# Batch 0 of an attention and two MLPs as a separate straight-line program with its own buffers

## What was changed

Batch 0 no longer goes through the slots that the other batches use; every engine has a program of its own for it. All loads of batch 0 (k, q, v) are issued at the start with a buffer for each, which overlay the parts of w_hi and w_lo that are filled late; then the first four weight blocks and the first loads of batch 1. TensorE sums the 8 keys of a group by 8 accumulated matmuls with the identity, for each of two heads, where GpSimd added and TensorE transposed once; GpSimd goes on pooling v. Scores of unit u+1 are issued ahead of the value product of unit u-2 and the turning of the probabilities of unit u-1. Probabilities have three buffers. The first 512 tokens of the result are written straight into the chunk's input xc, and only the last 64 tokens go to DRAM. The first two blocks of w_lo are formed by GpSimd, the last unit's probabilities are scaled by VectorE, and the first hidden matmuls are placed between the last units. Nothing is issued to TensorE to fill its gaps.

```diff
+        with (nc.sbuf_tensor("skip_lo", [P, NF // 2, 2 * DM], F32),
+              nc.sbuf_tensor("first_kv", [SP_, 2 * KD, 2, POOL * D], F32) as first_kv,
+              nc.sbuf_tensor("skip_hi", [P, NF // 2, 2 * DM], F32),
+              nc.sbuf_tensor("first_q", [QT, KD, 2 * NJ, 2, D], F32) as first_q,
+              nc.sbuf_tensor("first_p", [QT, 3, GRP * SP_], F32) as first_p):
+            pass
+        w_lo = sb("w_lo", [P, NF, 2 * DM], F32R)
...
+        def first_q_bank(u):
+            return bank_a if u % 2 else ps_h[:, 0, :]
+
+        def first_score_bank(u):
+            return bank_b if u % 2 else ps_h[:, 1, :]
+
+        first_k, first_v = first_kv[:, 0:KD], first_kv[:, KD:2 * KD]
+
+        def first_tail(hp):
+            return xo_hl[:, 1, :, hp * (S - CHUNK):(hp + 1) * (S - CHUNK)]
...
+            def first_load_k(hp):
+                sp.dma_start(first_k[:, hp], k_v[0, hp]).then_inc(k_first[hp], DMA)
+
+            def first_load_v(hp):
+                sp.dma_start(first_v[:, hp], v_v[0, hp]).then_inc(v_first[hp], DMA)
+
+            def first_load_q(hp):
+                for a in range(2):
+                    sp.dma_start(first_q[:, hp, :, a, :], q_pair[0, hp, :, :, a, :]).then_inc(q_first[hp], DMA)
+
+            def first_store_x(hp):
+                sp.wait_ge(x_split, 2 * hp + 2)
+                sp.dma_start(xs_v[hp, :, :, CHUNK:S], first_tail(hp).bitcast(F32)).then_inc(x_stored[1], DMA)
...
-            first = At(0)
-            attention_loads(first)
-            for s in range(SLOTS):
-                attention_slot(first, s)
-                if 4 <= s < 12 and s % 2 == 0:
-                    load_w((s - 4) // 2, w_in, w_out, (s - 4) // 2)
-                load_x_slot(first, 0, s)
-
+            first_load_k(0)
+            first_load_q(0)
+            first_load_v(0)
+            first_load_k(1)
+            first_load_q(1)
+            first_load_v(1)
+            first_load_k(2)
+            first_load_q(2)
+            first_load_k(3)
+            first_load_q(3)
+            first_load_v(2)
+            first_load_v(3)
+            for n in range(4):
+                load_w(n, w_in, w_out, n)
             attention_loads(At(1))
+            for hp in range(KD):
+                first_store_x(hp)
...
+            def first_add_v(hp, i):
+                raw = first_v[:, hp]
+                width = POOL * D >> i + 1
+                if i == 0:
+                    pool.wait_ge(v_first[hp], DMA)
+                else:
+                    pool.wait_ge(first_add, 2 * hp + i)
+                if i == 2:
+                    if hp >= 2:
+                        pool.wait_ge(pv_ready, 2 * (hp - 1))
+                    nc.gpsimd.tensor_tensor(v_sum[:, hp % 2], raw[:, :, 0:width], raw[:, :, width:2 * width],
+                                            ALU.add).then_inc(first_v_pooled, 1)
+                else:
+                    nc.gpsimd.tensor_tensor(raw[:, :, 0:width], raw[:, :, 0:width], raw[:, :, width:2 * width],
+                                            ALU.add).then_inc(first_add, 1)
+
+            def first_scale(u):
+                pool.wait_ge(recip_done, u + 1)
+                nc.gpsimd.tensor_tensor(groups(first_p[:, u % 3]), groups(first_p[:, u % 3]), row_stat(u % 2, 3),
+                                        ALU.mult).then_inc(first_probs, 1)
+
+            def first_w_lo(n):
+                pool.wait_ge(w_hi_done, n + 1)
+                nc.gpsimd.tensor_tensor(w_lo[:, n, :], stage[:, n, :], w_hi[:, n, :].bitcast(F32),
+                                        ALU.subtract).then_inc(w_first, 1)
...
-            for s in range(SLOTS):
-                attention_slot(At(0), s)
+            for hp in range(2):
+                for i in range(3):
+                    first_add_v(hp, i)
+            first_scale(0)
+            first_add_v(2, 0)
+            first_scale(1)
+            first_add_v(2, 1)
+            first_scale(2)
+            first_add_v(2, 2)
+            first_add_v(3, 0)
+            first_scale(3)
+            first_add_v(3, 1)
+            first_scale(4)
+            first_add_v(3, 2)
+            first_scale(5)
+            first_w_lo(0)
+            first_scale(6)
+            first_w_lo(1)
...
+            def first_x_hi(u):
+                act.wait_ge(pv_ready, u + 1)
+                pv = ps_y[:, 2 + u % 2, :]
+                if u % 2 == 0:
+                    nc.scalar.copy(xc[:, 0, 0, u // 2, 0:HALF], pv[:, 0:HALF]).then_inc(x_hi_done, 1)
+                else:
+                    nc.scalar.copy(xc[:, 0, 0, u // 2, HALF:CHUNK], pv[:, 0:CHUNK - HALF])
+                    nc.scalar.copy(first_tail(u // 2)[:, 0], pv[:, CHUNK - HALF:HALF]).then_inc(x_hi_done, 1)
...
-                attention_slot(At(0), s)
-            split_w(0)
-            split_w(1)
-            attention_slot(At(0), SLOTS - 1)
-            split_w(2)
+            act.wait_ge(zeroed, 1)
+            nc.scalar.activation(warm_exp[:], half_bias[:], ACT.Exp)
+            act.wait_ge(consts_ready, 1)
+            first_copy_q(0)
+            first_copy_q(1)
+            for u in range(NU):
+                if u >= 2:
+                    first_copy_p(u - 2)
+                first_exp(u)
+                if u + 2 < NU:
+                    first_copy_q(u + 2)
+                if u >= 2:
+                    first_x_hi(u - 2)
+                if u >= 5:
+                    split_w(u - 5)
+            for u in (NU - 2, NU - 1):
+                first_copy_p(u)
+                first_x_hi(u)
...
+            def last_scale():
+                u = NU - 1
+                dve.wait_ge(recip_done, u + 1)
+                nc.vector.tensor_tensor(groups(first_p[:, u % 3]), groups(first_p[:, u % 3]), row_stat(u % 2, 3),
+                                        ALU.mult).then_inc(last_probs, 1)
...
+            def first_x_lo(u):
+                dve.wait_ge(x_hi_done, u + 1)
+                pv = ps_y[:, 2 + u % 2, :]
+                if u % 2 == 0:
+                    nc.vector.tensor_tensor(xc[:, 0, 1, u // 2, 0:HALF], pv[:, 0:HALF],
+                                            xc[:, 0, 0, u // 2, 0:HALF].bitcast(F32),
+                                            ALU.subtract).then_inc(x_split, 1)
...
-            for s in range(SLOTS - 1):
-                attention_slot(At(0), s)
-            split_w(0)
-            split_w(1)
-            attention_slot(At(0), SLOTS - 1)
+            for u in range(NU):
+                first_shift(u)
+                if u >= 1:
+                    first_sums(u - 1)
+                if u >= 2:
+                    first_x_lo(u - 2)
+            first_sums(NU - 1)
+            last_scale()
+            first_x_lo(NU - 2)
             split_w(2)
+            first_x_lo(NU - 1)
...
+            def first_turn_q(u):
+                bank = first_q_bank(u)
+                if u % 2 == 0:
+                    pe.wait_ge(k_first[u // 2], DMA)
+                    for e in range(POOL):
+                        for a in range(2):
+                            mm = nc.tensor.matmul(bank[a * D:(a + 1) * D, HALF:HALF + SP_],
+                                                  first_k[:, u // 2, a, e * D:(e + 1) * D], ident[0:SP_, 0:SP_],
+                                                  start=(e == 0), stop=(e == POOL - 1))
+                    mm.then_inc(k_turned, 1)
+                    pe.wait_ge(q_first[u // 2], 2 * DMA)
+                for j in range(NJ):
+                    mm = nc.tensor.transpose(bank[:, j * QT:(j + 1) * QT],
+                                             first_q[:, u // 2, u % 2 * NJ + j].rearrange("p a d -> p (a d)"),
+                                             ident[0:QT, 0:QT])
+                mm.then_inc(q_turned, 1)
+
+            def first_scores(u):
+                pe.wait_ge(q_copied, u + 1)
+                pe.wait_ge(k_copied, 2 * (u // 2 + 1))
+                if u >= 2:
+                    pe.wait_ge(shifted, u - 1)
+                for j in range(NJ):
+                    mm = nc.tensor.matmul(first_score_bank(u)[0:QT, j * 2 * SP_:(j + 1) * 2 * SP_],
+                                          q_t[:, j * QT:(j + 1) * QT], k_bd[:], start=True, stop=True)
+                mm.then_inc(scores_ready, 1)
+
+            def first_turn_p(u):
+                if u == NU - 1:
+                    pe.wait_ge(last_probs, 1)
+                else:
+                    pe.wait_ge(first_probs, u + 1)
+                if u:
+                    pe.wait_ge(p_copied, u)
+                for a in range(2):
+                    for j in range(NJ):
+                        mm = nc.tensor.transpose(ps_y[0:SP_, a, j * QT:(j + 1) * QT],
+                                                 first_p[:, u % 3, (2 * j + a) * SP_:(2 * j + a + 1) * SP_],
+                                                 ident[0:QT, 0:QT])
+                mm.then_inc(probs_turned, 1)
+
+            def first_pv(u):
+                pe.wait_ge(p_copied, u + 1)
```

(73 more changed lines are left out.)

160 lines of the change are left out of this document (88 added, 72 removed).

## The program it belongs to

```python
# attention: q, k, v are 8 batches x 8 heads x 576 x 64
k_p = k.reshape(B, H, S // 8, 8, D).mean(axis=3)
v_p = v.reshape(B, H, S // 8, 8, D).mean(axis=3)
scores = (1 / sqrt(D)) * q @ k_p^T
attn = exp(scores - max(scores)); attn = attn / (sum(attn) + 1e-9)
x = attn @ v_p                                # to 4608 tokens x 512
h = maximum(x @ w_in, 0); x = (h * h) @ w_out # 512 -> 2048 -> 512
h = x @ w_in2                                 # second MLP
g = where(h >= 1, h, where(h <= -1, 0, (h + 1) ** 2 / 4))
out = g @ w_out2
```

## Baseline

| | us |
|---|---|
| median of 3 runs | 1787.77 (1787.12 to 1789.12) |
| the profiled execution | 1784.99 |
| its span | 1783.2 |
| TensorE (PE) busy | 1750.7, 98% of the span |
| VectorE (DVE) busy | 761.4, 43% |
| ScalarE (ACT) busy | 551.2, 31% |
| GpSimd (POOL) busy | 235.8, 13% |
| share of the chain that ended last on TensorE | 95% |

### One profiled run, no edit

One profiled execution on the slowest core, in us unless ns is written; L12 is line 12 of the kernel. 1 busy time (PEld: TensorE's weight loads), 2 busy tenths in 40 slices (PEclk: granted clock), 3 DMA queues, 4 the chain that ended last, 5 costly groups with the idle time before them and its releaser, 6 DMA issues.

```text
span 1783.2 us, 21965 instructions
## 1 busy us (share of the span) xinstructions
PE 1750.7 (98%) x8160; PEld 1412.3 (79%) x8160; DVE 761.4 (43%) x1208; ACT 551.2 (31%) x965; POOL 235.8 (13%) x264
## 2 busy tenths in 40 slices
PE   6899999999999999999999999999999999999999
PEld 4577778777777777778888788888888888888887
DVE  4564444434344443442235434343434343434343
ACT  3444333333333333332224322222222222222222
POOL 5342312313132232320000000000000000000000
PEclk8899999999999999999999999999999999999999
DMA  6454314242242322323025302020101020201000
GB/s 180 133 153 149 91 54 129 74 128 75 70 123 74 122 86 71 119 64 119 1 95 165 119 1 71 1 71 0 71 0 71 0 71 0 71 0 71 0 24 24
DMA packets 122436, 131.03 MB, mean 73 GB/s; under 512 B 44032, under 2 KB 76800, under 8 KB 122368
## 3 DMA queue, kind: packets, MB, share of 16 engines
q1 hardware_dynamic: 122368, 130.05, 23.3%
HBM read 82.84 MB, written 47.19 MB: 73 GB/s over the span
## 4 chain that ended last, share of the span: by engine, by line
PE 95%; DVE 2%; DMA 1%; ACT 1%; POOL 1%; issue 0%; SPq 0%; ACTq 0%; POOLq 0%
PE ps_h L715 44%; PE ps_y L737 44%; PE ps_a L657 2%; PE ps_a L684 2%; PE ps_a L700 2%; PE ps_a L672 1%; DVE sq_f L563 1%; DMA attn_out_hl<-xo_hl 1%; POOL kv_raw L392 0%; DVE probs L543 0%; DVE stat L541 0%; ACT act_f L462 0%; DMA kv_raw<-in_v 0%; DVE w_lo L532 0%; DMA xc<-attn_out_hl 0%
## 5 line engine op out<-in xcount | busy, mean ns | idle before, releaser
L715 PE MATMUL ps_h<-xc,w_hi 128*128 128x512 f32 x2304 | 721.4, 394 | 3.1 <-DMA xc<-attn_out_hl 2.1
L715 PEld LDWEIGHTS ps_h<-xc,w_hi 128*128 128x128 f32 x2304 | 426.5, 188 | 98.5 <-issue 11.7
L715 PE MATMUL ps_h<-xc,w_lo 128*128 128x512 f32 x1152 | 450.3, 391 | 0.0
L737 PE MATMUL ps_y<-w_hi,g_hl 128*128 128x512 f32 x1152 | 378.3, 389 | 3.1 <-DVE stage L587 2.2
L737 PE MATMUL ps_y<-g_hl,w_hi 128*128 128x512 f32 x1152 | 367.3, 400 | 2.6 <-DVE g_hl L567 2.6
L563 DVE TENSOR_TENSOR sq_f<-act_f 128x512 f32<-128x512 f32 x144 | 112.3, 780 | 421.5 <-ACT act_f L462 421.5
L737 PEld LDWEIGHTS ps_y<-g_hl,w_hi 128*128 128x128 f32 x1152 | 210.2, 188 | 58.6 <-issue 15.6
L737 PEld LDWEIGHTS ps_y<-w_hi,g_hl 128*128 128x128 f32 x1152 | 216.3, 188 | 49.0 <-DVE stage L587 2.6
L715 PEld LDWEIGHTS ps_h<-xc,w_lo 128*128 128x128 f32 x1152 | 216.5, 188 | 46.9
L469 ACT ACTIVATE act_f<-act_f,half_bias 128x512 f32<-128x512 f32 x144 | 104.1, 723 | 478.5 <-DVE act_f L574 478.5
L737 PE MATMUL ps_y<-g_hl,w_lo 128*128 128x512 f32 x576 | 226.5, 393 | 0.0
(11 more groups left out here) (52 smaller groups left out, 905.7 us busy)
## 6 DMA issues: line engine op xcount, KB each, us to landing
attn_out_hl<-xo_hl SPq DMA_DIRECT2D x64, 288.0 KB, 2.3
xc<-attn_out_hl SPq DMA_DIRECT2D x36, 512.0 KB, 3.9
mlp_out_hl<-stage SPq DMA_DIRECT2D x36, 512.0 KB, 4.3
xc<-mlp_out_hl SPq DMA_DIRECT2D x36, 512.0 KB, 5.9
kv_raw<-in_k SPq DMA_DIRECT2D x32, 288.0 KB
q_raw<-in_q SPq DMA_DIRECT2D x128, 72.0 KB, 2.0
kv_raw<-in_v SPq DMA_DIRECT2D x32, 288.0 KB
out<-stage SPq DMA_DIRECT2D x36, 256.0 KB, 2.1
```

What stands on the lines that cost most here:

```text
L715: mm = nc.tensor.matmul(ps_h[:, f % 2, :], left[:, f, kd * P:(kd + 1) * P], xc[:, buf, right, kd, :], start=(kd == 0 and n == 0), stop=(kd ...
L737: mm = nc.tensor.matmul(ps_y[:, m, :], left, right, start=(f == 0 and n == 0), stop=(f == NF - 1 and n == 2))
```

## Expected

From the MLP's first output matmul on, TensorE was taken as the bound, so its start counts: 6 us (round trip), 5 (loads) and 1 (clock beyond pooling) make 12, from 62.96 to near 51 us; forecast 1776 us, range 1767 to 1786.

## On the chip

Run time stayed within half a per cent, down by 0.44%.

The changed kernel takes 1779.09 us (median of 6 runs, 1777.56 to 1780.49), beside 1786.9 us for the kernel before (6 runs, 1784.52 to 1789.12). The ratio is 0.9956 with a 95% interval of 0.9943 to 0.9968: some 7.8 us faster. The profiled execution took 1779.8 us, with a span of 1778.0 us.

A forecast was written before the change was run, and what follows sets the result against it.

The forecast's parts named there:

- the first term: End of batch 0: dropping the last store to DRAM and its reading back, 2.21 and 4.01 us, saves some 6 us.
- the term of the clock: TensorE in batch 0: low clock some 20 us, then mostly high; this covers the pooling of k and about 1 us more.
- The end is set by when the first output matmul starts: MLP onward: TensorE-bound and unchanged, so each microsecond taken before that matmul, at 62.96 us before, comes off the total.
- The loads issued at once: Batch 0: no load waits for a buffer, so the 7.96 us behind one store can go; counted as 5 us.
- The pooling of k on TensorE: Batch 0, added work: 4.4 us a pair of heads, about 2.5 if overlapping; 10 to 18 us over four pairs.
- the first output near 51 us: End of batch 0: gains of 6, 5 and 1 us bring the first output matmul from 62.96 to near 51 us.
- The rival of the forecast: Batch 0: low clock to its end, pooling paid in full, first output at 65 to 67 us, 1791 us; slower given 0.07.

## Looking back

### Why the prediction was right, and where it was off

The forecast was 1776 us with a range of 1767 to 1786, some 11 to 12 us faster; measured were 1779.09 us and a gain of 7.8 us. Direction and range hold, and the gain was forecast half as large again as it came. That the number lies well inside the range is in part luck: the first term was too small and the term of the clock too favourable, and the two errors offset each other (some 11 us in place of 6, and a pooling whose 5.0 us net the clock didn't pay back).

**The main cause of the gain is that the result of batch 0 no longer goes through DRAM on its way to the first chunk.** With only that round trip put back into the changed kernel it took 1789.2 us, 3.5 us more than the kernel before beside it (1785.7 us), and not 7.8 us less. So taking the round trip out is worth about 11 us there, and everything else in the change together costs some 3.5 us as long as the round trip stays. The share depends on the order in which the parts are added: the direct write alone, put into the kernel before, gave 4.2 us, and the rest of the change added 3.6 to that.

**The round trip, forecast at 6 us: right mechanism, undersized within this kernel.** Store and load took 2.21 and 4.11 us on the chain when put back. TensorE then stands idle for 7.5 us, the granted clock falls to the low level (1.2 GHz) within that wait, and the first twelve output matmuls take 4.62 us in place of 3.01. With the same wait filled by 32 useless matmuls the clock stayed high and the kernel took 1786.4 us: some 3 to 4 of the 11 us are the clock. Added alone to the kernel before, the direct write gave 4.2 us, less than forecast; a late load of q (6.97 us on its chain) and a 3.4 us stretch at the low clock were still there.

**The end is set by when the first output matmul starts: nearly right.** It moved from 62.96 to 58.98 us, 4.0 us. But behind 250 us the same work lay 5.6 us earlier. The kernel before has a stretch of 3.4 us at the low clock just behind that matmul, which costs 1.7 us, and the changed one has none. The clock is a part of the path that doesn't end where the stage ends.

**The loads issued at once, forecast at 5 us: direction supported, size open.** With the loads held back one by one the kernel took 1794.5 us, 15.7 us slower than the changed kernel relative to the runs of before beside each. But that order was harsher than the old one, with three exposed loads of v of 4.4, 4.4 and 5.9 us, so it gives no price for the old one. With the direct write alone in the kernel before, the 7.96 us behind a store gave way to 6.97 us for a load of q in the same place, so taking the stores out hardly shortened that part of the path. An estimate bounds what the loads gave: the rest of the change added 3.6 us to the direct write though its pooling cost 5.0 net, so all its other parts together, the loads among them, gave some 8.6.

**The pooling of k on TensorE, forecast at 4.4 us a pair, or 2.5 with the two heads overlapping: the lower one was right.** It took 2.19 us a pair at the low clock and 1.45 us where the clock rose in it, some 8 us for the four pairs where 10 to 18 were forecast. Leaving out 28 of 32 instructions gained 5.0 us net. For the first pair that gained only 0.8 us, as TensorE then waits 0.65 us for q; that some of the rest falls into waits too is likely and wasn't measured.

**The step that failed is the clock, and with it the first output near 51 us.** The forecast had TensorE at the low clock for some 20 us and then mostly at the high one, so that the clock would pay for the pooling and 1 us more, with units of about 3.5 us and the first output near 51 us. The rise came at 21.9 us as forecast, but the high level held for 6.9 us only; from 28.8 to 49.2 us the clock was at the low level again, with TensorE 19.12 of 20.4 us busy. The forecast held waits for loads responsible for the low stretch of the kernel before, and expected it to go with them. But there the clock fell between 33 and 34 us, before the wait of 3.35 us for q that began at 34.25; only waits of 0.43 and 0.66 us lay close ahead of it. In the changed kernel the low stretch came all the same, with a DMA share of 0.17. It set in within 1 us of a wait of another kind: 1.94 us for probabilities that GpSimd scaled. In that stretch a TensorE at half speed carries the fourth pooling, scores and the first hidden matmuls. By estimate its 19.12 us of work would have taken some 9.6 at the high level, which is enough to account for the 8 us between 51 and 58.98; no run shows this kernel without the stretch. The rival of the forecast, a low clock to the end of batch 0 with the first output at 65 to 67 us, came half true: the low level lasted to 49.2 us, and the output still came at 58.98.

**Was leaving TensorE idle right?** It wasn't the reason for the gain. With the gaps filled at the start the kernel took 1777.3 us, and with one or two useless matmuls for each unit besides 1775.7 us, against 1779.1, with overlapping intervals. Filling brought the first rise of the clock forward from 21.9 to about 10.5 us, but low stretches of 13.6 and 17.0 us followed. Both began inside an idle gap of TensorE that the added matmuls had left, 1.66 and 1.74 us long, a wait for probabilities as in the changed kernel. What triggers them isn't settled: with k pooled by GpSimd a gap of 1.87 us brought no fall in the 9 us behind it. And a batch 0 with no such gap wasn't tried, so it stays open whether idle time is what the high level was lost by.

**A better version.** k pooled by VectorE, which in the changed kernel waits for its first scores until 10.28 us anyway, took 1773.7 us, 12.5 us below the kernel before (ratio 0.9936, 0.9919 to 0.9952) against 7.8 for the changed kernel. With k pooled by GpSimd there was no gain (1778.2 us): GpSimd scales the probabilities in the chain, and TensorE waited up to 2.60 us for it, where in the changed kernel it had waited 1.94. Splitting VectorE's results one unit later on top gave 1775.2 us in the median, no further gain that these runs show.

### What to carry to other kernels

Where a stage runs ahead of the dense part of a kernel, read TensorE's level from the durations of a repeated instruction (here 1.65 against 0.90 us for the same scores) before pricing work moved onto it; at the low level it was the busiest engine here, and an instruction took nearly twice as long. A wait through DRAM just ahead of dense matmuls can cost more than its length, because the clock may fall in it (here some 3 to 4 us on top of 7 to 8). Before matmuls are added to hold the clock up, look where TensorE stands idle just ahead of each fall: here they were put elsewhere, and what filling those gaps gives wasn't tried. And of the engines that could take work off the chain, choose one that is idle at that time: VectorE paid here, GpSimd didn't.

### What the runs showed of the hardware that was not expected

- After its first rise TensorE's clock fell back and then stayed low for long stretches though it was mostly busy: 20.4 us in the changed kernel (19.12 us busy, without a gap from 29 to 41 us), 17.0 us with matmuls added in its gaps (16.19 us busy), 13.7 us with k on VectorE (12.51 us busy).
- The Trainium skill ("TensorE: Matmul & The Clock Gate", Part 1: The HAM clock gate) has the low clock come back after idleness. The fall in a wait for DRAM agrees with it, with 7.5 us idle. The long stretches began in or within 1 us of much shorter gaps, 1.94 us in the changed kernel, 1.66 and 1.74 us with matmuls added, 1.87 us with k on VectorE; but with k on GpSimd a gap of 1.87 us, from 30.46 us, brought no fall before 41 us. What else it takes these runs don't tell.
- These stretches differ between executions of one kernel, and with them the time: with k on VectorE and its results split one unit later, 1769.7 and 1770.0 us at a mean granted clock of 0.998, and 1775.2 to 1775.9 us at 0.993 or 0.994. The profiled execution of 1770.0 us had only two low stretches of about 3.4 us behind the first rise. Gains of 2 or 3 us in such a stage can't be told from this with three to five runs.
- The clock record of the trace begins with its first change; ahead of it the clock column reads 1.00, while instructions take the time of the low level (1.65 us for scores that took 0.90 later). So a high mean clock can also hide a late first rise: with the loads of batch 0 held back one by one it was 0.999 in the slowest execution, where the level rose at about 72 us.
- A VectorE operation on 96x6 elements with one source in SBUF, 0.17 us otherwise, took 1.16 us from 46.90, until a subtraction of 128x1024 on GpSimd ended (2.37 us from 45.66), and 1.22 us from 20.19 beside an addition of 72x512 there (1.26 us from 20.12). With that subtraction on VectorE it took 0.61 us for the same unit, beside additions on GpSimd, and 0.17 us for the two before it. The Trainium skill ("SBUF — State Buffer") describes a pair of ports that VectorE and GpSimd hold in turn for whole instructions; the trace agrees with that, with 1.16 and 1.22 us beside 0.17, but no run tells the ports from another cause.
